# Smaller first loads, two mask limits spread by a product, masks built from distances, and weight splits cut into quarters, at the start of a one-core attention and expert kernel

**Trace summary.** How to read it: one execution, slowest core, us unless ns; L and a number is a source line. 1 busy time by engine, 2 the same in 40 slices (tenths; PEclk the granted TensorE clock), 3 DMA queues, 4 the chain that set the end, 5 groups by cost and what they waited for, 6 DMA issues and landing times.

```text
span 583.8 us, 8856 instructions
## 1 busy us (share of the span) xinstructions
PE 538.2 (92%) x3209; PEld 467.8 (80%) x3210; DVE 275.7 (47%) x712; ACT 210.8 (36%) x414; POOL 41.2 (7%) x93
## 2 busy tenths in 40 slices
PE   2998799999479999999929999999999999999997
PEld 1776677777469999999828898999998898998986
DVE  5755555554344525555734664433434334433332
ACT  2554555555103424445513432322224222332222
POOL 4000000000020001110140000020001000000000
PEclk9997999999859999999969999999999999999999
DMA  7287378551215958999843200030001100010001
GB/s 187 74 296 270 107 286 299 158 194 37 77 37 172 333 181 302 338 359 354 284 145 126 72 1 1 0 109 0 1 1 64 44 0 0 0 54 1 1 0 54
DMA packets 47941, 73.24 MB, mean 125 GB/s; under 512 B 16736, under 2 KB 16736, under 8 KB 47904
## 3 DMA queue, kind: packets, MB, share of 16 engines
q1 hardware_dynamic: 43568, 64.36, 32.1%
q0 software_dynamic: 1840, 6.03, 3.3%
q10 hardware_dynamic: 2496, 2.38, 1.2%
HBM read 58.09 MB, written 14.68 MB: 125 GB/s over the span
## 4 chain that ended last, share of the span: by engine, by line
PE 89%; DVE 4%; issue 3%; DMA 2%; ACT 1%; POOL 0%; DVEq 0%; POOLq 0%; ACTq 0%
PE ps_g L1190 23%; PE ps_out L1190 23%; PE ps_h L1398 12%; PE ps_y L1190 9%; PE ps_pv L1277 7%; PE ps_qk L1209 5%; PE ps_turn L1233 4%; PE ps_turn L1259 2%; PE ps_pv L1289 1%; DMA lim_i<-in_window 1%; PE ps_x L1417 1%; PE ps_x L1367 1%; PE ps_turn L1249 1%; PE ps_turn L1241 1%; DVE prob L936 1%
## 5 line engine op out<-in xcount | busy, mean ns | idle before, releaser
L1190 PE MATMUL ps_g<-x_hi,w_hi 128*128 128x384 f32 x256 | 87.3, 341 | 1.5 <-DVE x_lo L1152 1.5
L1190 PE MATMUL ps_g<-x_lo,w_hi 128*128 128x384 f32 x256 | 86.8, 339 | 0.0
L1190 PE MATMUL ps_g<-x_hi,w_lo 128*128 128x384 f32 x256 | 86.6, 338 | 0.0
L836 ACT ACTIVATE g_raw<-ps_g 128x384 f32<-128x384 f32 x64 | 31.5, 492 | 129.5 <-PE ps_g L1190 129.3
L1160 DVE TENSOR_SCALAR g_raw<-g_raw 128x384 f32<-128x384 f32 x64 | 23.1, 362 | 116.0 <-ACT g_raw L836 116.0
L1190 PE MATMUL ps_out<-w_hi,g_hi 128*128 128x512 f32 x192 | 75.5, 393 | 1.4 <-DVE g_lo L1168 1.4
L1190 PE MATMUL ps_out<-w_lo,g_hi 128*128 128x512 f32 x192 | 75.9, 396 | 0.0
L1190 PE MATMUL ps_out<-w_hi,g_lo 128*128 128x512 f32 x192 | 75.6, 394 | 0.0
L1398 PEld LDWEIGHTS ps_h<-xg_t,up_w 128*128 128x128 f32 x576 | 68.5, 199 | 1.9 <-issue 1.2
L1398 PE MATMUL ps_h<-xg_t,up_w 128*128 128x128 f32 x576 | 68.7, 282 | 0.8 <-ACT xg_t L786 0.8
L840 ACT ACTIVATE g_hi<-g_raw 128x384 fp32r<-128x384 f32 x64 | 33.7, 526 | 62.4 <-DVE g_raw L1163 62.4
(11 more groups left out here) (136 smaller groups left out, 687.3 us busy)
## 6 DMA issues: line engine op xcount, KB each, us to landing
raw<-in_moe_w SPq DMA_DIRECT2D x16, 1024.0 KB, 7.3
up_w<-in_moe_w SPq DMA_DIRECT2D x16, 1024.0 KB, 10.1
raw<-in_moe_w_in SPq DMA_DIRECT2D x4, 1024.0 KB, 7.5
raw<-in_moe_w_out SPq DMA_DIRECT2D x4, 1024.0 KB, 6.2
slots<-zeros SPq DMA_DIRECT2D x2, 1792.0 KB, 9.6
k_pair<-in_k SPq DMA_DIRECT2D x8, 432.0 KB, 4.5
q_pair<-in_q SPq DMA_DIRECT2D x8, 384.0 KB, 3.3
v_pad<-in_v SPq DMA_DIRECT2D x16, 192.0 KB, 4.7
```

What stands on the lines that cost most here:

```text
L836: act.activation(g_raw[f % GB][:], ps_g[f % 2][:, 0:TW], ACT.Exp).then_inc(g_exp_done, 1)
L1190: last = pe.matmul(to, w, x, start=start and m == 0, stop=stop and m == 2)
```

**Timings so far.**

| what | us |
|---|---|
| median of 3 runs (lowest, highest) | 585.41 (584.91, 585.82) |
| the profiled execution | 585.61 |
| its span in the trace | 583.8 |
| TensorE busy in the span | 538.2 (92%) |
| first matmul starts | 8.74 |
| attention ends (last gate addition on VectorE) | 152.8 |

**Task.**

```
scores = q @ k.T / sqrt(64)                    # 2 batches x 8 heads, 768 positions
keep   = (key < n_sink) | (0 <= query - key < window)      # n_sink = 4, window = 128
a      = softmax(where(keep, scores, -1e9));  x = a @ v    # x: 1536 tokens x 512
# experts: a token with x @ w_skip > 0 goes to expert argmax(x @ w_gate) of 8
x[t]  += gate[t] * (relu(x[t] @ w1[e]) @ w2[e])            # w1[e] 512x1024, w2[e] 1024x512
h      = x @ w_in;  out = where(h > 0, h, exp(h) - 1) @ w_out   # 512 -> 2048 -> 512
```

**Change tried.**

- The limits go to one partition each. VectorE converts them there; one product of PE with a row of ones (`one_row`, into `ps_lim`) spreads them over 128 partitions, and VectorE copies them to `limits`. The flag is computed on one partition.
- Pair 0's keys and queries are loaded in parts: the first span of 288 keys (SP) and the first 256 queries (ScalarE's queue, ahead of `wg`) have a semaphore of their own, `first_loaded`, for units 0 and 1; the rest is waited for at unit 2. Pair 1's keys and queries are issued after pair 0's values.
- Masks come from `far`, an array of distances (query minus key) that GpSimd makes in a few instructions at its start; keys ahead of the query get a million added. `mask_constants` is now two or three instructions, and `mask` and mask 0 stand before the branch on VectorE, the exponentials of unit 0 before the branch on ScalarE. ScalarE also takes one exponential of a zero (`warm`) at its start. `rel` and others are made later by GpSimd.
- The general arm is written in loops over tiles. Its work is the same in other loops; it does not run here.
- Pieces 0 and 1 are split in quarters of 512 columns: ScalarE at the end of steps 8 to 11 and 16 to 19, VectorE two steps later each.

The diff, cut to what runs:

```diff
-            first, every = 2 * QT, QT
-            n, rest = divmod(unit - first, every)
-            return n if rest == 0 and 0 <= n < NP else None
+            n, rest = divmod(unit - (QT + 2), QT + 2)
+            return (n, rest) if 0 <= n < NP and rest < 4 else None
...
-            sp.dma_start(lim_i[:, 2:4], window.bitcast(I32).partition_broadcast(P)).then_inc(limits_loaded, 16)
-            load_keys(0)
-            load_keys(1)
+            sp.dma_start(lim_i[:, 2:4], window.bitcast(I32).rearrange("(o w) -> o w", o=1)).then_inc(limits_loaded, 16)
+            sp.dma_start(k_pair[0][:, 0:SPAN], keys_of(0)[:, 0:SPAN]).then_inc(first_loaded, 16)
+            sp.dma_start(k_pair[0][:, SPAN:], keys_of(0)[:, SPAN:]).then_inc(qk_loaded[0], 16)
+            sp.dma_start(q_pair[0][:, 2 * P:], queries_of(0)[:, 2 * P:]).then_inc(qk_loaded[0], 16)
             sp.wait_ge(pads_set, 2)
             load_values(0)
+            load_keys(1)
...
+            iota(far[:], [[-1, 2 * P]], start=P, by_partition=1)
+            pool.wait_ge(iotas_done, 2)
+            pool.tensor_scalar(ahead[:], far[:, P:], 0.0, FAR, ALU.is_lt, ALU.mult).then_inc(far_step, 1)
+            pool.wait_ge(far_step, 1)
+            pool.tensor_tensor(far[:, P:], far[:, P:], ahead[:], ALU.add).then_inc(far_step, 1)
+            iota(column[:], [[1, SK]])
...
-                    if split_beside(u) is not None:
-                        split_act(act, split_beside(u))
+                    if quarter_beside(u) is not None:
+                        hi_quarter(act, *quarter_beside(u))
...
+                biased(dve.tensor_scalar(band, distance, limits[:, 1:2], gone, ALU.is_ge, ALU.mult))
+                if i == 1:
+                    biased(dve.memset(bias_of(1)[:, P:OWN], gone))
+                if i >= 2:
+                    sinks = bias_of(i)[:, P:OWN] if i % 2 else bias_of(i)[:, 0:SK]
+                    biased(dve.tensor_copy(sinks, sink_bias[:]))
+                else:
+                    dve.wait_ge(bias_step, biases[0])
+                    biased(dve.tensor_tensor(bias_of(i)[:, 0:SK], bias_of(i)[:, 0:SK], sink_bias[:], ALU.max))
...
-                    if split_beside(u) is not None:
-                        split_dve(dve, split_beside(u))
+                    if quarter_beside(u - 2) is not None:
+                        lo_quarter(dve, *quarter_beside(u - 2))
...
-                if i == 0:
+                if u == 0:
+                    pe.wait_ge(first_loaded, 32)
+                elif u == 2 or i == 0:
                     pe.wait_ge(qk_loaded[p % 2], 32 * (p // 2 + 1))
...
+            pe.wait_ge(limits_cast, 2)
+            pe.matmul(ps_lim, one_row[:], lim[:], start=True, stop=True).then_inc(limits_spread, 1)
             qk(0)
             qk(1)
```

More of the change, by code:

```diff
@@ L167, in build @@
             n_chunks = sb("n_chunks", [P, 1])
-            lim_i = sb("lim_i", [P, 4], I32)
-            lim = sb("lim", [P, 2])
+            lim_i = sb("lim_i", [1, 4], I32)
+            one_row = sb("one_row", [1, P])
+            warm = sb("warm", [P, 1])
+            lim = sb("lim", [1, 2])
             sink_end = sb("sink_end", [P, 1])
             window_end = sb("window_end", [P, QT])
-            flag = sb("flag", [P, 4])
+            own_first = sb("own_first", [P, QT])
+            flag = sb("flag", [1, 4])
             flag_i = sb("flag_i", [1, 1], I32)
             rel = sb("rel", [P, S])
+            far = sb("far", [P, 2 * P])
+            ahead = sb("ahead", [P, P])
+            column = sb("column", [P, SK])
+            sink_bias = sb("sink_bias", [P, SK])
+            limits = sb("limits", [P, 2])
             with ExitStack() as banded:
@@ L240, in build @@
                 scope.append(logits)
[L241 to L242 removed]
+                x_t = sb("x_t", [P, DC, P])
+                x_row = sb("x_row", [P, D])
+                ps_xt = psum("ps_xt", [P, DC, P])
                 ps_l = psum("ps_l", [P, 512])
@@ L708, in _, with exponentials @@
                           allow_slow_non_contiguous=True).then_inc(gate_loaded, 16)
+            def exponentials(u):
+                for h in range(2):
+                    n = 2 * u + h
+                    act.wait_ge(low_ready, n + 1)
+                    out_ = prob_of(u, h)
+                    act.activation(out_, out_, ACT.Exp, bias=low[:, n % 4:n % 4 + 1],
+                                   scale=-1.0).then_inc(prob_ready, 1)
+            act.wait_ge(zeros_set, 1)
+            act.activation(warm[:], idle[:], ACT.Exp)
+            exponentials(0)
             fits = is_banded(act)
             with act.If(fits > 0):
[L713 to L721, removed]
                 exponentials(1)
@@ L759, in _ @@
                                   ).then_inc(head_loaded, 16)
-                    for i in range(QT):
+                    with act.Fori(0, QT) as i:
+                        act.dma_start(q_sb[:], q_t[bass.ds(h, 1)].rearrange("o d s -> (o d) s")[:, bass.ds(i * P, P)]
+                                      ).then_inc(head_loaded, 16)
                         act.wait_ge(least_ready, h * QT + i + 2)
@@ new lines, in mask @@
+            def mask(u, h):
+                n = 2 * u + h
+                w = span(u % QT)[1]
+                gone = u // 2 - 2
+                if gone >= 0 and gone % PG and h == 0:
+                    dve.wait_ge(sinks_packed, sinks_before(gone) + 1)
+                dve.wait_ge(qk_done, n + 1)
+                dve.tensor_tensor_reduce(out=prob_of(u, h), in0=ps_qk[n % 4][:, 0:w], in1=bias_of(u % QT),
+                                         scale=-SCALE, scalar=BIG, op0=ALU.add, op1=ALU.min,
+                                         accum_out=low[:, n % 4:n % 4 + 1]).then_inc(low_ready, 1)
@@ L900, in _ @@
+            dve.wait_ge(limits_spread, 1)
+            dve.tensor_copy(limits[:], ps_lim).then_inc(limits_step, 1)
+            dve.wait_ge(limits_step, 3)
+            dve.wait_ge(iotas_done, 3)
+            dve.wait_ge(far_step, 2)
+            biased(dve.tensor_scalar(sink_bias[:], column[:], limits[:, 0:1], -NEG / SCALE, ALU.is_ge, ALU.mult))
+            mask_constants(0)
+            mask(0, 0)
+            mask(0, 1)
             fits = is_banded(dve)
             with dve.If(fits > 0):
-                biased = chain(bias_step)
@@ L940, in values_of @@
                 def values_of(j):
                     return ps_pv[j % 2][:, 0:2 * PV].rearrange("p (t h d) -> p t h d", t=2, h=2)
-                for u in range(2):
-                    mask_constants(u)
-                    mask(u, 0)
-                    mask(u, 1)
+                mask_constants(1)
+                mask(1, 0)
+                mask(1, 1)
                 for u in range(STEPS):
```

171 lines of the change are left out of this document (93 added, 78 removed).

**After the run.** New time over old: 0.9772, so faster.

| | median, us | lowest to highest | profiled execution | its span |
|---|---|---|---|---|
| before | 585.62 (4 runs) | 584.91 to 586.30 | 585.61 | 583.8 |
| changed | 572.70 (4 runs) | 572.32 to 573.41 | 573.41 | 571.4 |

The ratio is 0.9772 with a 95% interval of 0.9759 to 0.9786: the changed kernel is faster by 2.3%. The forecast was 572.0 with a range of 568.8 to 575.8.

A forecast was written before the change was run, and what follows sets the result against it. TensorE, busy 92% of the span, bounds the kernel, so gains lie where it waits or runs slowly. Start 3.6, splits 7.0 and jump 2.8 sum to 13.4 us off 585.6; median forecast 572.0, range 568.8 to 575.8.

The forecast's parts named there:

- the three places: Where TensorE waits or runs slowly: the start, the split of the first two weight pieces, the jump over the general arm.
- Splits: Weight pieces 0 and 1: quarters remove TensorE's standing and the slow clock; 7.0 us, from 3.8 to 7.85.
- what is paid back: Quarters ahead of `turn_sinks`, after steps 9, 11 and 17, delay TensorE by 0.4 us each; 0.8 us off the 7.85.
- Jump: End of attention: VectorE's shorter jump over the general arm saves 2.8 of 3.07 us; lower end nothing.
- two fetches: Two 8 KB instruction fetches at the jump, taken as evidence that its distance costs the wait.
- if the fetch remains: Sign at the jump: the prediction would be wrong if the instruction fetch were still there.
- Start: Up to `turn_unit(1)`: earlier limits, first loads and lighter masks gain 3.6 us, from 2.0 to 5.6.
- next is late: the gate's weights: TensorE's banded arm: the gate's weights come last, landing at 8.8 us, putting `turn_unit(1)` at 10.7.
- The jump did not stay: Rival at the end of attention: same fetches, the jump's wait remains, 574.8 us; chance 0.14.
- the start was not held: Rival: limits and first keys no earlier, or gate's weights at 10.3; 573.6 us, 574.5 if both; chance 0.14.
- the quarters were exposed: Rival: each of eight ScalarE quarters costs 0.5 us and the clock falls once; 577.7 us at worst; chance 0.09.
- raw piece 1: Weight load needed in step 16, slack about 9.5 us; rival of a late landing, slower than before, chance 0.02.

The follow-up runs named there:

- the fills: Changed kernel with 110 or 55 memsets that never run added to VectorE's general arm, lengthening the jump: 575.45 us with 110, 573.79 us with 55.
- two edits: Changed kernel with GpSimd's large memsets reordered (572.47 us), or the gate's waits moved to its first product (573.68 us); both together 573.09 us.

**Why the prediction was right, and where only its sum was.**

The direction, the three places and the size held: 572.7 against 572.0, 12.2 us gained between the profiles where 13.4 were forecast.

**Splits, 7.0 forecast, 6.5 measured.** The mechanism stood as told, with the clock at 1.00 and all pairs between 15.9 and 16.74 us (16.1 to 17 were forecast). The term for what is paid back was too small: 1.31 us in place of 0.8. The three exposed quarters it counted cost 0.30, 0.24 and 0.23 us, together the 0.8, and their place, before a step with sinks, is confirmed by the kernel with quarters in every second step. What the term lacked are 0.35 us in step 19, which it held to be covered and whose cause is open, and 0.2 in small differences.

**Jump, 2.8 forecast, 2.5 measured.** 0.54 us stay in place of the 0.27 I left. That the instructions passed over are the cause, and that there is a step between 117 and 171 of them, is shown by the fills. My reason from "two fetches" was no reason: two stand about the jump in the changed kernel as well. By the letter of my own sign ("if the fetch remains") that would count against me; what went is the wait. The Trainium skill, "Runtime: NRT & Kernel Launch", Instruction fetch mechanics, says that a taken branch to a target outside what has been fetched costs a fetch, and the all-or-nothing wait agrees with that form. By its two pages of 256 instructions no jump here would have stalled by its distance alone; one of 117 did not and those of 171 and 172 did.

**Start, 3.6 forecast, 3.62 measured, but from errors that cancel.** The first keys and queries came 0.9 us earlier than taken (3.8, not 4.7), and the gate's weights at 7.5, not 8.8. Against that, VectorE's steps from limit to mask 0, put at 1.9 us "at 0.2 to 0.3 each", lasted from 2.72 to 6.62. That is the step that failed: the durations came from rows in which GpSimd ran only short instructions (0.15 to 0.5 us) beside them or none, and the change puts the convert beside its fill of 1.83 us and the first masks beside two of 0.5. And "next is late: the gate's weights" was wrong: the kernel with those waits moved gains nothing at unit 1. What bound `turn_unit(1)` was the branch, mask 1 and the exponentials behind the late unit 0. My sign for it, `turn_unit(0)` released by the gate's load, is half there in the rows (PEld names it, PE names the exponentials), which shows how little a name of a releaser decides when two come within 0.2 us. How the start's gain splits among its parts was tested for one: with the short runs back `turn_unit(1)` loses 1.9 of its 3.8 us. The masks ahead of the branch, the lighter masks and the cut of pair 0's loads were not undone singly.

**What the sum left out.** "Behind the jump all stages hang on TensorE or on loads that VectorE and TensorE release, so the shift stays" was wrong by 0.48 us. The gather's issue shifted with the rest, but it had been hidden by only 0.1 us, and it took 3.96 us in place of 3.5. Had it taken 3.5 again, it would have landed within 0.1 us of the end of the products beside it.

**The rivals.** The jump did not stay, the start was not held, the quarters were exposed by half a microsecond more than forecast without a fall of the clock, and raw piece 1, issued at 29.6 and landed after 11.7 us, was there long before step 16.

**What to carry to other kernels.**

Before a step is moved next to another engine's work, look at what GpSimd does in those microseconds: a fill of 1.8 us there made a convert of two numbers cost 1.9. Gains at the start add up only in the order of who is last: two edits that moved `turn_unit(1)` by 0.2 us and by nothing moved it by 0.9 together. A transfer that is hidden by a tenth of a us becomes a wait as soon as it takes a little longer, so ask at every join what lands second.

**What the runs showed of the hardware.**

**VectorE and GpSimd.** Converts and tensor-scalar operations of VectorE ended within 0.15 us of the long fill or iota that GpSimd ran beside them (1.91 for 0.20, 1.20 for 0.15, 0.69 for 0.34), for two elements as for 16,384, while its own fills (0.38) and the operation with two tensor inputs at 6.39 (0.19) took their usual time beside GpSimd's. The Trainium skill, "SBUF — State Buffer", Who interferes with whom, names this: copies, casts and tensor-scalar operations can take a pair of ports that GpSimd also uses, whole instructions at a time, whereas an operation with two tensor inputs only contends with a GpSimd instruction that reads. The rows agree on the first count for GpSimd's fills and iotas, and on the second as far as they go: no wide operation with two inputs stands beside an instruction of GpSimd that reads. One kind of row does not fit the first count: beside GpSimd's own tensor-scalar operations VectorE's were not held until these ended. In the changed kernel this one lies within GpSimd's making of `ahead` (1.52 to 2.19), and why it is not held is open:

```profile
1.78 0.15 DVE L933 TENSOR_SCALAR identity<-iota_tri 128x128 f32<-128x128 f32 x1
```

**When the clock rises.** These are rows of the same step, four products of 288 columns: in the changed kernel, in the one with quarters in every second step, and in the changed kernel once more. All had come to this point at the same time:

```profile
14.55 1.04 PE ps_qk L1278 x4
```

```profile
14.54 0.68 PE ps_qk L1278 x4
```

```profile
14.55 1.26 PE ps_qk L1278 x4
```

The granted clock reads 1.00 in all three, so again only the durations tell (1.33 at the lower level, 0.76 at the upper): in the second the clock was already at its upper level, in the third still at the lower. Over seven executions with `turn_unit(1)` at 10.18 or 10.19 the first mark lay between 19.74 and 20.84, with a mean of 20.27. The kernel before's start gave 23.82 and, with the quarters, 24.63. So a difference of one us at the first mark of two profiles says nothing here; `turn_unit(1)` does (13.96 against 10.18), and the start's 3.62 is one draw from a value nearer 3.8 to 4.

**Short runs.** 256 runs of 8 bytes at the head of two queues kept the loads behind them to 13 GB/s in the fourth microsecond, where 370 flowed without them.
